# Where the softmax epsilon is added and how a block's probabilities are normalized, in an attention kernel with two MoE layers

## The diff under test

The addition of epsilon to the sums of batch 0 moves from VectorE to GpSimd (`sum_of`), at the head of each slot in GpSimd's order of work, with a semaphore of its own (`sum_done`). In batches 1 to 3 it stays on VectorE. In all batches the two multiplications of a block, one for each head by a scalar per partition, become one `tensor_tensor` over both heads, with the reciprocals broadcast along the columns. The counts of VectorE's own chain of semaphores follow.

```diff
@@ -227,6 +227,7 @@
         s_done = sem("s_done")
         neg_done = sem("neg_done")
         exp_done = sem("exp_done")
+        sum_done = sem("sum_done")
         dve_chain = sem("dve_chain")
         norm_done = sem("norm_done")
         pT_done = sem("pT_done")
@@ -834,8 +835,16 @@
                 pool.affine_select(out=new, in_=new, compare_op=ALU.is_ge, fill=0.0, base=0,
                                    pattern=[[0, 2], [1, nq]], channel_multiplier=-1).then_inc(pT_out, 1)
 
+            def sum_of(j):
+
+                sums = psums[0:span(j % QT)[0], j % 2, :]
+                pool.wait_ge(exp_done, j + 1)
+                pool.tensor_scalar(sums, sums, EPS, None, ALU.add).then_inc(sum_done, 1)
+
             def stretch(events, n0, u0):
                 for what, *a in events:
+                    if what == "slot" and a[0] == 0 and 0 <= a[1] - 1 < STEPS:
+                        sum_of(a[1] - 1)
                     if what == "w" and u0 == 0:
 
                         piece_both(a[0], 0, (a[0] // 2 + 1) * 16, 0)
@@ -1649,22 +1658,25 @@
                     fold(b, j)
                 if mine and not b:
                     biased(b, j, n, 0)
-                if before:
+                if before and b:
                     dve.wait_ge(exp_done, b * STEPS + j)
                     dve.tensor_scalar(sums, sums, EPS, None, ALU.add).then_inc(dve_chain, 1)
                 if mine:
                     biased(b, j, n, 0 if b else 1)
                 if before:
-                    dve.wait_ge(dve_chain, b * (2 * STEPS) + (2 * j - 1))
+                    if b:
+                        dve.wait_ge(dve_chain, STEPS + (b - 1) * (2 * STEPS) + 2 * j - 1)
+                    else:
+                        dve.wait_ge(sum_done, j)
                     dve.reciprocal(inv, sums).then_inc(dve_chain, 1)
                 if mine and b:
                     biased(b, j, n, 1)
                 if before:
-                    dve.wait_ge(dve_chain, b * (2 * STEPS) + 2 * j)
-                    for h in range(2):
-                        p = prob_of(b, j - 1)[0:nq, h, columns(b, j - 1)]
-                        last = dve.tensor_scalar(p, p, inv[:, h:h + 1], None, ALU.mult)
-                    last.then_inc(norm_done, 1)
+                    dve.wait_ge(dve_chain, STEPS + (b - 1) * (2 * STEPS) + 2 * j if b else j)
+                    both = columns(b, j - 1)
+                    p = prob_of(b, j - 1)[0:nq, :, both]
+                    dve.tensor_tensor(p, p, inv.unsqueeze(2).to_broadcast([nq, 2, both.stop - both.start]), ALU.mult
+                                      ).then_inc(norm_done, 1)
 
             def o_lo(b, blocks, written):
 
@@ -1728,7 +1740,7 @@
             for w in range(B):
                 stretch(window_events(w + 1), w)
 
-            links = [B * STEPS * 2]
+            links = [(2 * B - 1) * STEPS]
 
             def link(ins):
                 links[0] += 1
```

## The program it belongs to

```python
scores = np.where(mask, scores + bias[None], -1000000000.0)
scores = scores - np.max(scores, axis=-1, keepdims=True)
attn = np.exp(scores)
attn = attn / (np.sum(attn, axis=-1, keepdims=True) + 1e-09)
return np.matmul(attn, v).astype(np.float32)
...
x = _moe_ref(x=x, **moe_kwargs)      # relu(x @ w_in)**2 @ w_out
return _moe2_ref(x=x, **moe2_kwargs) # gated sum of 8 experts
```

## Where the time went without the edit

| what | value |
|---|---|
| time, median of 3 runs | 1992.82 us (1990.3 to 1994.77) |
| profiled execution, its own time | 1997.11 us |
| its span | 1995.4 us |
| TensorE matmuls busy | 1978.6 us (99%) |
| VectorE busy | 1472.8 us (74%) |
| GpSimd busy | 1428.6 us (72%) |
| chain that ended last | PE 94%, DVE 4%, ACT 1%, issue 1% |

### One profiled run, no edit

How to read it: one execution, slowest core, us unless ns; L and a number is a source line. 1 busy time by engine, 2 the same in 40 slices (tenths; PEclk the granted TensorE clock), 3 DMA queues, 4 the chain that set the end, 5 groups by cost and what they waited for, 6 DMA issues and landing times.

```text
span 1995.4 us, 38095 instructions
## 1 busy us (share of the span) xinstructions
PE 1978.6 (99%) x13501; PEld 1904.3 (95%) x13501; DVE 1472.8 (74%) x3146; ACT 817.0 (41%) x1762; POOL 1428.6 (72%) x1742
## 2 busy tenths in 40 slices
PE   8999999999999999999999999999999999999999
PEld 5999999999988999999899999999999999999998
DVE  8876867756588777777786777777778777777777
ACT  7665656645334333333343333333333333333332
POOL 5544555465589998999877777777788777777774
PEclk9999999999999999999999999999999999999999
DMA  5444444322377888778788666666657666656664
GB/s 155 124 121 115 122 111 114 96 70 85 133 280 287 308 314 311 295 293 312 265 315 322 264 252 230 269 240 242 268 229 272 264 234 252 264 226 262 253 234 168
DMA packets 132028, 447.49 MB, mean 224 GB/s; under 512 B 27936, under 2 KB 61216, under 8 KB 119584
## 3 DMA queue, kind: packets, MB, share of 16 engines
q1 hardware_dynamic: 131584, 445.14, 61.6%
q10 hardware_dynamic: 288, 0.30, 0.0%
HBM read 323.24 MB, written 122.16 MB: 223 GB/s over the span
## 4 chain that ended last, share of the span: by engine, by line
PE 94%; DVE 4%; ACT 1%; issue 1%; DMA 0%; POOL 0%; DVEq 0%; ACTq 0%; SPq 0%
PE bank L1122 34%; PE bank L1195 23%; PE bank L1254 12%; PE bank L1062 9%; PE bank L1055 9%; PE bank L1046 1%; PE bank L1008 1%; PE bank L1020 1%; DVE fw L1829 0%; PE bank L1211 0%; DVE prob L1666 0%; ACT prob L1340 0%; PE bank L1028 0%; PE bank L978 0%; DVE xl L1687 0%
## 5 line engine op out<-in xcount | busy, mean ns | idle before, releaser
L1122 PE MATMUL bank<-xh,ehl 128*128 128x384 f32 x2688 | 731.6, 335 | 0.5 <-DVE xl L1687 0.5
L1122 PEld LDWEIGHTS bank<-xh,ehl 128*128 128x128 f32 x2688 | 490.4, 188 | 3.5 <-DVE u L1801 0.8
L1122 PE MATMUL bank<-xl,ehl 128*128 128x384 f32 x1344 | 450.0, 335 | 0.0
L1872 DVE SCALAR_TENSOR_TENSOR z_half<-bank,gate,z_half 128x256 f32<-128x256 f32 (+1 forms) x555 | 310.9, 569 | 37.7 <-PE bank L1195 37.7
L789 POOL TENSOR_TENSOR wl<-stage,wh 128x256 fp32r<-128x256 f32 x256 | 201.1, 807 | 140.1 <-ACT wh L1324 138.9
L1195 PE MATMUL bank<-fhl,accr 128*128 128x256 f32 x2016 | 261.8, 282 | 0.4 <-DVE z_half L1872 0.3
L1195 PEld LDWEIGHTS bank<-fhl,accr 128*128 128x128 f32 x2016 | 256.3, 190 | 1.2 <-DVE z_half L1872 1.0
L1122 PEld LDWEIGHTS bank<-xl,ehl 128*128 128x128 f32 x1344 | 252.9, 188 | 1.2
L1195 PE MATMUL bank<-fhl,gs 128*128 128x256 f32 x1953 | 253.1, 282 | 0.0
L1195 PEld LDWEIGHTS bank<-fhl,gs 128*128 128x128 f32 x1953 | 248.3, 190 | 0.0
L1254 PE MATMUL bank<-fhl,gh 128*128 128x512 f32 x768 | 239.3, 393 | 5.0 <-DVE z_sb L1851 3.7
(11 more groups left out here) (157 smaller groups left out, 3797.5 us busy)
## 6 DMA issues: line engine op xcount, KB each, us to landing
ehl<-kept SPq DMA_DIRECT2D x64, 1792.0 KB, 8.9
fhl<-kept SPq DMA_DIRECT2D x64, 1792.0 KB, 7.8
kept<-ehl SPq DMA_DIRECT2D x32, 1792.0 KB, 7.8
kept<-fhl SPq DMA_DIRECT2D x32, 1792.0 KB, 6.5
stage<-in_moe_w_in_dram SPq DMA_DIRECT2D x64, 256.0 KB, 3.1
stage<-in_moe_w_out_dram SPq DMA_DIRECT2D x64, 256.0 KB, 2.6
fw<-in_moe_w_dram SPq DMA_DIRECT2D x32, 512.0 KB, 6.2
ew<-in_moe_w_dram SPq DMA_DIRECT2D x32, 256.0 KB, 2.7
```

The source lines that it names most:

```text
L1122: done = pe.matmul(ps, w[r][:, a, kc, :], x[:, b, kc, :], start=(first and kc == 0 and w is eh and x is xh), stop=(kc == 1 and w is el), s ...
L1872: dve.scalar_tensor_tensor(out=z, in0=ps, scalar=weight, in1=z, op0=ALU.mult, op1=ALU.add).then_inc(q_read, 1)
```

## Measured

Change in run time: +0.45%.

The changed kernel takes 2003.31 us (median of 22 runs, 1998.38 to 2010.25) against 1994.99 us for the kernel before (22 runs, 1990.27 to 2000.46). The ratio is 1.0045, 95% interval 1.0036 to 1.0054: slower by 9.0 us, 7.2 to 10.8 (the ratio times 1995). The profiled execution took 2001.54 us.

The account below looks back on a forecast made before the run. The prediction took TensorE to bound the kernel from the first window on, with VectorE pacing batch 0. 7.5 + 1 - 3 = about 5.5 us later gave 1998.3 us, between 1994.5 and 2002.5.

Parts of the forecast that it names:

- Only batch 0 counts: Whole kernel: only batch 0, the first 48 us, where VectorE paces the slots, can move the end; elsewhere TensorE bounds it.
- Block 1's reciprocal can't come before about 16.6 us: Batch 0, block 1: its sum stands behind weight piece 0 on GpSimd, stalling VectorE 7.5 us; before, the reciprocal came at 9.05.
- the wait behind the bias tables: Batch 0, block 0: this wait is covered by the 7.5 us stall at block 1, so the two don't add.
- About 1 us is lost by the joined multiplication: Batch 0, VectorE: joined 512 columns take about 0.68 us against 0.63 for the pair, about 1 us lost.
- Later pieces keep pace with the sums: Batch 0, GpSimd: later pieces take about 2.1 us per two slots of about 2 us, their data landed; sums keep pace.
- some 3 us of gain come off the stall: Batch 0, VectorE: losing the small addition saves some 0.2 us under contention, 2 to 3 us over 20 blocks.
- The other side: Batch 0: shorter, uncontended VectorE slots win back the whole stall over 18 blocks, about 1991 us; faster by over 0.2%: 0.06.

## Looking back

### Why the prediction was right in its direction and wrong in its size

The main cause: on GpSimd the small sums of the first batch's softmax stand, in program order, behind weight pieces. The sum of block 1 stands behind the first piece, whose data land at 14.2 us; VectorE's reciprocal of that block came at 16.65 us instead of 9.05, TensorE waited with it, and the delay was not made up by the end of the batch (8.00 us at the last block). With the epsilon move alone the kernel was 11.0 us slower (ratio 1.0055, 1.0037 to 1.0073); with the joined multiplication alone it was 3.0 us faster (0.9985, 0.9975 to 0.9996). The order is the cause: with epsilon of three blocks back on VectorE and the other seventeen on GpSimd, putting the weight pieces later in GpSimd's order, and nothing else, moved the first-layer matmul from 56.22 to 51.26 us (49.47 before, 58.00 in the changed kernel). That kernel was 3.8 us slower than before (1.0 to 6.8), the changed one 9.0 (7.2 to 10.8). The Trainium skill, "PSUM — Partial Sum Buffer", section "Engine vs sequencer instructions", says that the queues of ScalarE, VectorE and GpSimd are strictly first in, first out; by that rule a small ready instruction can't pass a large one that waits. The trace agrees: block 1's exponentials ended at 8.02 us, its sum ran at 16.40, behind piece 0.

Point by point:

- Only batch 0 counts, for TensorE bounds the rest: right. Between 150 and 250 us TensorE is busy 100.00 of 100.00 us before and after, while VectorE's work fell from 74.30 to 72.85 us.
- Block 1's reciprocal can't come before about 16.6 us, a stall of 7.5 us, and the wait behind the bias tables doesn't add: right. It came at 16.65, 7.60 later. With block 0's epsilon back on VectorE it came at 16.62, and the first-layer matmul at 57.96 instead of 58.00.
- About 1 us is lost by the joined multiplication: wrong in sign. It was priced from an undisturbed row (0.69 us for 512 columns against 0.61 to 0.63 for the pair, which is so), but beside GpSimd's pieces the pair was stretched more (1.36 against 1.03 us in block 4), and over batch 0 the joined form took 14.30 us against 15.44. With the joined form alone the last reciprocal came 1.3 us earlier than before, and in the changed kernel 0.9 us earlier than with the epsilon move alone. This term was 1.9 us too dear, the next one 4.2 us too cheap; that the one hid part of the other in the sum was luck.
- Later pieces keep pace with the sums, and with the lighter slots some 3 us of gain come off the stall: this is the step that failed. With the epsilon move alone the lag was 7.72 us at block 1 and 8.87 at the last: 1.2 us were added where 3 were to come off. In the changed kernel it grew from 7.60 us at block 1 to 10.12 at block 5, with TensorE at half clock until about 23 us, and came back to 8.00 at the last. From block 5 to the last the epsilon move alone shortened the way by 0.8 us (29.39 instead of 30.16), where 2 to 3 had been put on the whole batch; and the pieces did not stop slowing VectorE, for they now ran beside its multiplications (16.42 us over the batch against 15.44). In the changed kernel six later sums also waited behind a piece, 3.7 us together. TensorE left little room besides: between 25 and 50 us its matmuls, two dummy ones in each slot among them, were busy for 24.14 of 25 us (21.89 before). Which of these kept the rest of the lag was not separated. The clock alone did not: with dummy matmuls in the stalls the lag still was 7.69 us at block 1 and 7.30 at the end.
- Not foreseen: TensorE's clock. Idle from 7.7 to 13.2 us, it ran at 0.50 until about 23 us. Filling the stalls with dummy matmuls, which kept the clock full until 18 us, brought the last reciprocal 0.70 us forward. The Trainium skill, "TensorE: Matmul & The Clock Gate", section "HAM oscillation — how this bites in real kernels", says that work behind a wait can start at the throttled clock and pay for it. The trace agrees: four 128x128 transposes behind the stall took 1.09 us, and 0.60 at full clock. In the profile of the changed kernel the clock was low again at the start of the first layer, where twelve matmuls took 2.84 us instead of 1.80; with the epsilon move alone they took 1.79, so that this second fall is no part of the cause.
- The other side, that the lighter slots win back the whole stall, did not come: 8.00 us of lag were left.

So in place of 7.5 + 1 - 3 = 5.5 us the traces show 7.7 + 1.2 - 0.9 = 8.0 us at the last reciprocal: the stall, what came on top of it with the epsilon move alone, and what the joined multiplication gave back. The low clock at the start of the first layer adds 1.6 us in that one profile, 9.6 by the end of the first twelve matmuls (51.34 and 60.91 us); 9.0 (7.2 to 10.8) were measured. How much of the 1.6 us is in the median isn't known. Of the 5.0 us between the forecast of 1998.3 us and the median of 2003.31, 2.2 come from the starting point: the three runs that the forecast stood on had a median of 1992.82 us, the 22 later ones 1994.99.

### What to carry to other kernels

Before an operation moves to an idle engine, look at what stands ahead of it there in program order and when that ends: in the kernel before GpSimd was busy for only 8.4 us between 25 and 50 us, and still, when the sums were put there, VectorE got the first one behind a piece 7.6 us late and waited 0.3 to 0.8 us for six later ones. An engine that trails without harm, because nobody waits for it, becomes the pace of the whole as soon as a short link of the critical chain is put in its queue. Where one change has two parts, time them apart: here one alone gained 3.0 us (0.8 to 5.0) and the other lost 11.0 (7.4 to 14.6).

### What the runs showed of the hardware that was not expected

- The clock fell after almost equal waits in one profile and not in another. At the end of batch 0 TensorE waited 0.76 and 0.57 us for the last two blocks in the run with the joined multiplication alone, and the clock was 0.50 between 48 and 50 us; in the profile before the waits there were 0.69 and 0.58 us and the clock stayed at 1.00. The changed kernel, where it fell, had 0.65 and 0.78 us there; with the epsilon of block 0 back on VectorE it was 0.66 and 0.78, and the clock stayed at 1.00. What decides it isn't shown by these rows.
- After the stall the clock stayed at 0.50 and 0.53 although TensorE was busy again for 2.31 of 3 us and then for all of 3 us (17 to 20 and 20 to 23 us). The stall was paid for well after it had ended.
- Two operands instead of one did not make VectorE suffer more beside GpSimd: in block 4 the joined `tensor_tensor` over 512 columns took 1.03 us instead of 0.69, the pair of `tensor_scalar` over 256 1.36 instead of 0.62. GpSimd suffered more instead: its eight pairs of 128x256 subtractions took 13.86 us with the joined form alone and 11.58 before (11.58 too with the epsilon move alone).
